# One reciprocal instead of a logarithm, an exponential and a Newton step, longer written orders, and unread products on TensorE

**Profile.** One profiled execution on the slowest core, in us unless ns is written; L12 is line 12 of the kernel. 1 busy time (PEld: TensorE's weight loads), 2 busy tenths in 40 slices (PEclk: granted clock), 3 DMA queues, 4 the chain that ended last, 5 costly groups with the idle time before them and its releaser, 6 DMA issues.

```text
span 1005.0 us, 16322 instructions
## 1 busy us (share of the span) xinstructions
PE 948.9 (94%) x6340; PEld 862.1 (86%) x6340; DVE 636.4 (63%) x1084; ACT 560.8 (56%) x897; POOL 38.1 (4%) x76
## 2 busy tenths in 40 slices
PE   0779999998999989999999999999999999999998
...
DVE  6899989749868778687644675444445444444443
ACT  7889688647675677685634774224333243332322
...
PEclk9799999998999999999999999999999999999999
...
GB/s 218 175 165 150 144 80 117 58 95 138 21 157 66 59 174 20 68 119 11 113 18 1 168 139 56 1 1 63 1 64 0 1 64 1 29 35 1 32 0 33
DMA packets 35683, 71.69 MB, mean 71 GB/s; under 512 B 4208, under 2 KB 20720, under 8 KB 35568
## 3 DMA queue, kind: packets, MB, share of 16 engines
...
## 4 chain that ended last, share of the span: by engine, by line
PE 76%; DVE 9%; issue 4%; ACT 4%; DMA 4%; SPq 1%; POOL 0%; ACTq 0%; DVEq 0%; POOLq 0%
PE acc L1149 12%; PE hps L1129 11%; PE acc L1151 11%; PE acc L1150 11%; PE hps L1130 11%; PE hps L1131 11%; PE aps L1109 3%; PE aps L1080 3%; DMA qT<-t_a 2%; PE aps L1102 2%; DMA kT<-t_c 1%; ACT L671 1%; PE aps L1084 1%; DVE t_b L894 1%; DMA sides<-sides_dram 1%
## 5 line engine op out<-in xcount | busy, mean ns | idle before, releaser
L777 ACT ACTIVATE sp<-hps 128x512 f32<-128x512 f32 x96 | 57.5, 599 | 224.6 <-PE hps L1131 224.6
L1000 DVE TENSOR_SCALAR gh<-sp 128x512 fp32r<-128x512 f32 x96 | 41.0, 427 | 203.0 <-PE acc L1151 203.0
L989 DVE SCALAR_TENSOR_TENSOR sp<-hps,sp 128x384 f32<-128x384 f32 (+1 forms) x224 | 135.9, 608 | 40.5 <-ACT sp L770 31.3
L1149 PE MATMUL acc<-gh,wb_h 128*128 128x384 f32 x384 | 134.0, 349 | 4.1 <-ACT y_sb L787 2.7
L1151 PE MATMUL acc<-gh,wb_l 128*128 128x384 f32 x384 | 129.3, 337 | 0.0
L1150 PE MATMUL acc<-gl,wb_h 128*128 128x384 f32 x384 | 129.2, 336 | 0.0
L1149 PE MATMUL acc<-gh,wa_h 128*128 128x512 f32 x288 | 112.0, 389 | 0.0
L1150 PE MATMUL acc<-gl,wa_h 128*128 128x512 f32 x288 | 112.0, 389 | 0.0
L1151 PE MATMUL acc<-gh,wa_l 128*128 128x512 f32 x288 | 112.0, 389 | 0.0
L764 ACT ACTIVATE sp<-hps 128x384 f32<-128x384 f32 x128 | 62.4, 488 | 61.4 <-PE hps L1131 57.8
L998 DVE CAST gh<-sp 128x384 fp32r<-128x384 f32 x128 | 45.4, 355 | 70.9 <-PE acc L1151 70.1
...
## 6 DMA issues: line engine op xcount, KB each, us to landing
...
```

The source lines that it names most:

```text
L989: V.scalar_tensor_tensor(whole, hps[g % 3][:, 0:width(u)], 0.0, whole, ALU.max, ALU.add).then_inc(g_sum, 1)
L1149: MM(ps, w_h[:, f, d, :], gh[:, g % 2, 0:n], start=f == 0, stop=False)
```

**Timings so far.**

- median of 3 executions: 1009.23 us (1008.48 to 1009.39)
- the profiled execution: 1006.76 us, its span 1005.0 us
- TensorE (PE) busy: 948.9 us, 94%
- VectorE (DVE) busy: 636.4 us, 63%
- ScalarE (ACT) busy: 560.8 us, 56%
- GpSimd (POOL) busy: 38.1 us, 4%
- mean granted TensorE clock: 0.985

**Task.**

```python
mag = np.sqrt(a_re * a_re + a_im * a_im)
scale = np.minimum(mag, 0.999) / (mag + 1e-06)
a_re_n, a_im_n = (a_re * scale, a_im * scale)
for t in range(S):
    ar, ai = (a_re_n[:, :, t, :, None], a_im_n[:, :, t, :, None])
    new_re = ar * S_re - ai * S_im
    new_im = ar * S_im + ai * S_re
    S_re, S_im = (new_re + k_t v_t^T, new_im)
    y[:, :, t] = q_t S_re
x = y as [3072, 384]
h = x @ w_in;   x = (max(h, 0) + log1p(exp(-|h|))) @ w_out
h = x @ w2_in;  out = where(h > 0, h, exp(min(h, 0)) - 1) @ w2_out
```

**Modification.** Angle of the decay. Before: |re| (`abs_re`), its Ln and Exp(-x) as a first 1/|re| on ScalarE, one Newton step on VectorE (`r`, `t`, `s`), an arctangent, and three operations (`sgn`, `h1`, `h2`) for the half turn of a negative real part. After: `safe_re` (re + tiny) on ScalarE, `half` (0.5 or -0.5 where re is negative), `inv_re` (a reciprocal on VectorE, in place), `t` (capped reciprocal times im), the arctangent, and `h1` as one product with a constant. Orders: the written lists reach to the end of unit 3 instead of unit 1, and the table starts behind them; the constants are the first load of the list behind those of the decays. TensorE: instead of 18 products of two constant tiles (`warm.18`) once `qc.0` is done, 12 products of a constant tile that VectorE sets at its start, then one product behind each of 40 VectorE operations of the first three passes, and 2 between the items of chunks 0 to 2. Nothing reads their results.

```diff
-PREP_DVE = {"r": -0.33, "t": 0.33, "s": 1.0, "sq": 2.0, "sgn": 2.67, "h1": 3.33, "h2": 4.0, "mc": 4.0, "pscan": 4.67, ...
+PREP_DVE = {"half": -0.33, "inv_re": 0.0, "t": 0.67, "sq": 2.0, "h1": 3.33, "mc": 4.0, "pscan": 4.67, ...
-PREP_ACT = {"abs_re": -2.0, "ln_re": -1.5, "inv_re": -1.0, "sq_re": 0.5, ...
+PREP_ACT = {"safe_re": -1.0, "sq_re": 0.5, ...
-FIRST_UNITS = 2
+FIRST_UNITS = 4
-PREP_START = {3: (18.5, 0.55), 4: (34.5, 0.65), 5: (48.0, 1.0), 6: (62.5, 0.9)}
-CHUNK_START = {3: (35.5, 3.0), 4: (49.5, 3.8), 5: (65.0, 3.8), 6: (81.5, 3.8)}
+PREP_START = {5: (38.5, 0.75), 6: (65.0, 1.05)}
+CHUNK_START = {5: (71.0, 2.0), 6: (83.5, 3.1)}
 FIRST_DVE = """
-sq.0 mc.0 r.0 t.0 s.0 lscan.0 sq.1 clamp.0 sgn.0 h1.0 lcarry.0 least.0 bad.0 h2.0 qd.0 pscan.0 mc.1 ...
+sq.0 mc.0 lscan.0 sq.1 half.0 clamp.0 inv_re.0 mc.1 half.1 t.0 half.2 inv_re.1 inv_re.2 t.1 lcarry.0 least.0 bad.0 h1.0 t.2
+pscan.0 qd.0 ...
+hi.5 W inv_re.4 lo.5 W add.6 t.4 ...
 FIRST_ACT = """
-sq_re.0 abs_re.0 sq_im.0 ln_re.0 ln_w.0 inv_re.0 sq_re.1 inv_mag.0 ln_eps.0 sq_im.1 TRIG atan.0 EXP exp_up.0 ...
+sq_re.0 sq_im.0 ln_w.0 sq_re.1 inv_mag.0 ln_eps.0 safe_re.0 sq_im.1 safe_re.1 sq_re.2 ln_w.1 sq_im.2 exp_up.0 safe_re.2 TRIG
+atan.0 EXP ...
 FIRST_PE = """
-warm.18 S0.0 S1.0 T0.0 T1.0 Y0.0 G0.0 S0.1 ...
+fill.12 fill.0.sq fill.0.mc fill.0.lscan fill.1.sq ... fill.2.pscan S0.0 S1.0 fill.2 T0.0 T1.0 fill.2 Y0.0 fill.2 G0.0 S0.1 ...
 FIRST_SP = """
-W qk.0 W const v.0 v.1 v.2 W W W qc.0 qs.0 a.1 ...
+const qk.0 W W v.0 v.1 v.2 W a.1 qc.0 qs.0 W ...
...
-                    last = A(z, a_r, ACT.Abs)
-                elif what == "ln_re":
-                    ...
-                    last = A(x, z, ACT.Ln, bias=tiny[:, 0:1])
-                elif what == "inv_re":
-                    last = A(x, x, ACT.Exp, scale=-1.0)
+                    last = A(x, a_r, ACT.Identity, bias=tiny[:, 0:1])
...
                 elif what == "atan":
-                    last = A(x, z, ACT.Arctan, scale=-1.0)
+                    last = A(x, x, ACT.Arctan)
...
-                if what == "r":
-                    last = TT(z, z, x, ALU.mult)
+                if what == "half":
+                    last = STT(z, x, 0.0, c_sides[...][:, :, t0:t0 + t], ALU.is_lt, ALU.mult)
+                elif what == "inv_re":
+                    last = V.reciprocal(x, x)
                 elif what == "t":
-                    last = TT(x, a_i, x, ALU.mult)
-                elif what == "s":
-                    last = STT(z, z, 2.0, x, ALU.subtract, ALU.mult)
+                    last = STT(x, x, 1.0 / TINY, a_i, ALU.min, ALU.mult)
-                elif what == "sgn":
-                    last = TS(z, a_r, 0.0, -1.0 / np.pi, ALU.is_lt, ALU.mult)
                 elif what == "h1":
-                    last = STT(x, z, 0.5 / np.pi, x, ALU.add, ALU.mult)
-                elif what == "h2":
-                    last = STT(z, z, -np.pi / 2, c_sides[...][:, :, t0:t0 + t], ALU.mult, ALU.mult)
+                    last = TS(x, x, 0.5 / np.pi, None, ALU.mult)
...
+            V.memset(state[:, 0:2 * P], 0.5).then_inc(spare_set, 1)
...
-            def warm_up(n):
-                pe.wait_ge(prep[0], dve_n("qc", 0))
+            def fill(n, after=None):
+                if after is not None:
+                    pe.wait_ge(prep[after[0]], dve_n(after[1], after[0]))
                 for i in range(n):
-                    MM(hps[0][:, 0:P], c_ident[:, :], c_upto[:, :], start=True, stop=True)
-            pe.wait_ge(const_loaded, 48)
+                    MM(hps[0][:, 0:P], filler[:, 0:P], filler[:, P:2 * P], start=True, stop=True)
+            filler = state[:, 0:2 * P]
+            pe.wait_ge(spare_set, 1)
...
-    arrays["sides"] = np.tile(np.array([1.0, -1.0], np.float32), (P, TU // 2))
+    arrays["sides"] = np.tile(np.array([0.5, -0.5], np.float32), (P, TU // 2))
```

More of the change, by code:

```diff
@@ L53 @@
 W_ORDER = [0, 1, 8, 2, 9, 3, 10, 4, 11, 5, 12, 6, 13, 7, 14, 15]
-DVE_OPS = ["r", "t", "s", "sq", "sgn", "h1", "h2", "mc", "pscan", "wrap1", "wrap2", "pcarry", "lscan", "clamp", "lcarry",
-           "least", "bad", "qd", "kd", "qc", "qs", "kc", "ks"]
-ACT_OPS = ["abs_re", "ln_re", "inv_re", "sq_re", "sq_im", "atan", "ln_w", "inv_mag", "ln_eps", "exp_up", "exp_down", "abs_turn", "cos", "sin"]
+DVE_OPS = ["half", "inv_re", "t", "sq", "h1", "mc", "pscan", "wrap1", "wrap2", "pcarry", "lscan", "clamp", "lcarry", "least", "bad", "qd", "kd", "qc", "qs", "kc", "ks"]
+ACT_OPS = ["safe_re", "sq_re", "sq_im", "atan", "ln_w", "inv_mag", "ln_eps", "exp_up", "exp_down", "abs_turn", "cos", "sin"]
 def pass_of(c):
@@ L91 @@
 SLOTS = HD // SLOT
-PREP_DVE = {"r": -0.33, "t": 0.33, "s": 1.0, "sq": 2.0, "sgn": 2.67, "h1": 3.33, "h2": 4.0, "mc": 4.0, "pscan": 4.67, "wrap1": 5.67,
+PREP_DVE = {"half": -0.33, "inv_re": 0.0, "t": 0.67, "sq": 2.0, "h1": 3.33, "mc": 4.0, "pscan": 4.67, "wrap1": 5.67,
             "wrap2": 6.33, "pcarry": 6.34, "lscan": 7.0, "clamp": 8.0, "lcarry": 8.01, "least": 8.02, "bad": 8.03, "flag": 9.0,
             "qd": 9.01, "kd": 9.67, "qc": 11.33, "qs": 12.0, "kc": 12.33, "ks": 13.0}
-PREP_ACT = {"abs_re": -2.0, "ln_re": -1.5, "inv_re": -1.0, "sq_re": 0.5, "sq_im": 1.0, "atan": 2.0, "ln_w": 3.0, "inv_mag": 4.5,
+PREP_ACT = {"safe_re": -1.0, "sq_re": 0.5, "sq_im": 1.0, "atan": 2.0, "ln_w": 3.0, "inv_mag": 4.5,
             "ln_eps": 5.0, "exp_up": 8.5, "exp_down": 9.0, "abs_turn": 10.0, "cos": 10.5, "sin": 10.51}
-FIRST_UNITS = 2
+FIRST_UNITS = 4
 FIRST_STEPS = FIRST_UNITS * FT
-PREP_START = {3: (18.5, 0.55), 4: (34.5, 0.65), 5: (48.0, 1.0), 6: (62.5, 0.9)}
-CHUNK_START = {3: (35.5, 3.0), 4: (49.5, 3.8), 5: (65.0, 3.8), 6: (81.5, 3.8)}
+PREP_START = {5: (38.5, 0.75), 6: (65.0, 1.05)}
+CHUNK_START = {5: (71.0, 2.0), 6: (83.5, 3.1)}
 ITEMS = {("S", 0): 0.0, ("S", 1): 0.14, ("T", 0): 0.27, ("T", 1): 0.41, ("Y", 0): 0.59, ("G", 0): 0.77}
@@ L145 @@
 FIRST_DVE = """
[L146 to L157, removed]
@@ L158 @@
-hi.27 lo.27 qd.5 qc.5 add.28 hi.28 add.29 hi.29 lo.28 add.30 lo.29 add.31 hi.30 lo.30 hi.31 lo.31 add.32 hi.32 lo.32 add.33 G0.8
+sq.0 mc.0 lscan.0 sq.1 half.0 clamp.0 inv_re.0 mc.1 half.1 t.0 half.2 inv_re.1 inv_re.2 t.1 lcarry.0 least.0 bad.0 h1.0 t.2
+pscan.0 qd.0 wrap1.0 kd.0 wrap2.0 pcarry.0 lscan.1 h1.1 clamp.1 kc.0 sq.2 lcarry.1 least.1 bad.1 qc.0 pscan.1 qs.0 mc.2 wrap1.1
+ks.0 qd.1 wrap2.1 kd.1 pcarry.1 lscan.2 h1.2 clamp.2 kc.1 pscan.2 lcarry.2 least.2 bad.2 wrap1.2 qc.1 qd.2 wrap2.2 S0.0 qs.1
@@ new lines @@
+pcarry.2 kd.2 S1.0 flag.0 ks.1 W qc.2 kc.2 Y0.0 ks.2 qs.2 G0.0 S0.1 half.3 S1.1 flag.1 W sq.3 W inv_re.3 W Y0.1 mc.3 G0.1 t.3 S0.2
+flag.2 W S1.2 W lscan.3 clamp.3 h1.3 Y0.2 pscan.3 lcarry.3 least.3 bad.3 W wrap1.3 wrap2.3 add.0 pcarry.3 kd.3 hi.0 G0.2 lo.0 qd.3
+add.1 add.2 hi.1 hi.2 lo.1 lo.2 kc.3 qc.3 qs.3 add.3 hi.3 W lo.3 add.4 ks.3 hi.4 lo.4 add.5 half.4 hi.5 W inv_re.4 lo.5 W add.6
+t.4 hi.6 lo.6 W add.7 hi.7 h1.4 lo.7 add.8 W sq.4 hi.8 lo.8 pscan.4 S0.3 flag.3 add.9 S1.3 add.10 hi.9 add.11 W mc.4 lo.9 hi.10
@@ new lines @@
+lo.10 W W lscan.4 W clamp.4 Y0.3 G0.3 wrap1.4 S0.4 add.12 lcarry.4 least.4 bad.4 S1.4 hi.11 lo.11 kd.4 wrap2.4 Y0.4 pcarry.4 hi.12
+add.13 hi.13 G0.4 lo.12 add.14 S0.5 S1.5 lo.13 kc.4 hi.14 lo.14 Y0.5 qd.4 add.15 hi.15 qc.4 lo.15 add.16 hi.16 add.17 hi.17 ks.4
+lo.16 add.18 qs.4 lo.17 hi.18 lo.18 sq.5 add.19 hi.19 half.5 mc.5 lo.19 inv_re.5 add.20 t.5 hi.20 add.21 lo.20 lscan.5 hi.21
+add.22 hi.22 S0.6 flag.4 lo.21 clamp.5 S1.6 add.23 h1.5 pscan.5 Y0.6 lo.22 G0.6 S0.7 S1.7 hi.23 lcarry.5 least.5 bad.5 wrap1.5
@@ new lines @@
+add.24 wrap2.5 pcarry.5 kd.5 lo.23 hi.24 Y0.7 G0.7 S0.8 S1.8 add.25 lo.24 hi.25 lo.25 add.26 kc.5 ks.5 qd.5 hi.26 add.27 add.28
+hi.27 lo.26 lo.27 add.29 Y0.8 hi.28 add.30 lo.28 hi.29 lo.29 qc.5 hi.30 qs.5 lo.30 add.31 hi.31 add.32 lo.31 half.6 inv_re.6
+add.33 t.6 hi.32 lo.32 hi.33 add.34 G0.8 lo.33 sq.6 S0.9 flag.5 h1.6 add.35 mc.6 hi.34 S1.9 lo.34 pscan.6 wrap1.6 Y0.9 hi.35
+add.36 wrap2.6 G0.9 S0.10 lo.35 S1.10 lscan.6 clamp.6 hi.36 add.37 lo.36 G0.10 Y0.10 pcarry.6 lcarry.6 least.6 bad.6 hi.37 lo.37
@@ new lines @@
+kd.6 add.38 S0.11 hi.38 S1.11 qd.6 add.39 kc.6 qc.6 lo.38 add.40 hi.39 lo.39 ks.6 qs.6 hi.40 lo.40 add.41 add.42 hi.41 lo.41
+half.7 add.43 hi.42 lo.42 inv_re.7 t.7 hi.43 add.44 lo.43 Y0.11 add.45 h1.7 sq.7 hi.44 lo.44 hi.45 lo.45 mc.7 add.46 pscan.7 hi.46
+add.47 lo.46 lscan.7 hi.47 clamp.7 add.48 lo.47 lcarry.7 least.7 bad.7 hi.48 S0.12 flag.6 add.49 wrap1.7 S1.12 lo.48 wrap2.7 kd.7
+pcarry.7 Y0.12 add.50 G0.12 hi.49 S0.13 kc.7 ks.7 lo.49 hi.50 S1.13 add.51 Y0.13 add.52 lo.50 G0.13 hi.51 S0.14 lo.51 hi.52 lo.52
@@ L159 @@
+S1.14 Y0.14 add.53 add.54 hi.53 hi.54 add.55 lo.53 lo.54 add.56 qd.7 hi.55 hi.56 add.57 lo.55 hi.57 lo.56 lo.57 qc.7 add.58 hi.58
+add.59 hi.59 lo.58 add.60 add.61 lo.59 hi.60 hi.61 add.62 lo.60 hi.62 lo.61 add.63 lo.62 hi.63 lo.63 add.64 hi.64 lo.64 qs.7
+add.65 G0.14
 """.split()
 FIRST_ACT = """
-sq_re.0 abs_re.0 sq_im.0 ln_re.0 ln_w.0 inv_re.0 sq_re.1 inv_mag.0 ln_eps.0 sq_im.1 TRIG atan.0 EXP exp_up.0 abs_re.1 exp_down.0
```

(117 more changed lines are left out.)

12 lines of the change are left out of this document (5 added, 7 removed).

**Effect.** The edit cost 3.6% of the run time.

The changed kernel takes 1046.37 us (median of 4, 1043.64 to 1047.14) beside 1009.31 us for the kernel before: a ratio of 1.036 (95% interval 1.034 to 1.038). It is 37 us slower. The prediction had 996 us.

A forecast was written before the change was run, and what follows sets the result against it. TensorE was taken to set the end, through when its dense chain starts and what interrupts it. From 1009 us, 7 for the earlier start and 6 for orders and shorter preparations gave 996 us, range 984 to 1030.

The forecast's parts named there:

- The step that failed: VectorE passes: the reciprocal, priced by no row, counted as an ordinary operation, 0.55 us; three passes save 3.3 us.
- The rival: VectorE, 128x1152 passes: a reciprocal of 8 us adds 4 us before each of seven units' steps, about 1025 us; chance 0.35.
- Seven us at the start: Before TensorE's dense chain, which started at 64.5 us: shorter passes, earlier constants and full clock start it some 7 us earlier.
- the clock's three of them: First attention products on TensorE: full clock instead of 0.50 gives perhaps 3 us on the chain.
- The 2.6 us wait for the constants: VectorE's early wait for sides: loading the constants first ends these 2.6 us.
- the forecast 6: After the chain's start: written orders of units 2 and 3 filling TensorE's gap, together with shorter preparations, give 6 us.

**Why the prediction was wrong.**

**The main cause is the reciprocal on VectorE.** It takes 7.35 us for 128x1152, which the kernel does seven times, and 2.53 us for 128x384, which it does three times. With an ordinary product in its place (a multiplication by 0.02, 0.75 and 0.41 us, whose output isn't the reference's) and everything else as in the changed kernel, the time fell from 1046.4 to 997.5 us. All 49 us between the two, and so the whole loss of 37 us against the kernel before, hang on this instruction.

**The step that failed: the reciprocal was put down at the price of an ordinary operation, 0.55 us for 128x384.** No row of the trace before had one, and the prediction said so, yet took the cheap case as the likeliest. It measured 2.53 us. With it, the passes that should have saved VectorE work add some: four operations and part of a fifth go (5.4 us for 128x1152), half and the reciprocal come (1.35 + 7.35 = 8.7 us), and VectorE's busy time rises from 636.4 to 661.7 us. With the ordinary product it is 610.2 us. The kernel before had reached the inverse by a logarithm and an exponential on ScalarE and one Newton step of three operations on VectorE, 552 + 549 + 546 ns for 128x384, and the second of these, the product with the imaginary part, is still needed in the new code. No row could say so beforehand, but on VectorE that detour is cheaper than the instruction it avoids.

**The rival had the right mechanism and a sum that was too small.** This is the other road that the prediction named, with a chance of 0.35. It said that a reciprocal of 8 us would put 4 us net in front of each of seven units and give about 1025 us. The length was nearly that, and so were the seven times 4 us, where they belong: with the reciprocal in the written orders of the kernel before, VectorE worked 28.2 us more than in the kernel before and the time was 28.0 us longer (1037.3 us). But its 1025 us are, within 1, these 28 us on top of the forecast of 996 us, in which the shorter passes and the new orders stood as a gain already. In the new orders the reciprocal has to be counted from the ordinary product: it adds 52.5 us of work, and it added 48.9 us of time. The new orders, put down as a gain, cost 9 us with it (1046.4 against 1037.3 us). In TensorE's own time the 49 us are two things: 36.7 us more idle, and 12.1 us in which the same products take longer at a lower clock, 11.3 of these behind the first product of the dense block. The Trainium skill, page "VectorE: DVE Perf Modes", section "First, the fixed hardware budget", calls the reciprocal an iterative divide with a repeat count of 8. By that rule, an element costs several ordinary ones; the trace agrees in kind: from 128x384 to 128x1152 an element of the reciprocal costs (7349 - 2525) / 768 = 6.3 ns, one of a product of two tensors (1351 - 552) / 768 = 1.04 ns, six times less.

**VectorE's mean of 63% hid this.** Nearly all of the added work (52.5 us against the ordinary product) reached the end, though VectorE seems free a third of the time. Where nothing is prepared it is free: between 314.0 and 376.3 us of the changed kernel it worked 34.0 of 62.3 us and TensorE never waited, and no time was lost. Around the passes it has little room: with the ordinary product in place of the reciprocal it still worked 38.0 of the 40 us from 240 to 280 us. There is a second way besides the missing room, the length of one instruction that cannot be interrupted, since the sums that TensorE waits for stand behind it in VectorE's queue. Cutting each long reciprocal into three pieces with step operations between them gave back 9 of the 49 us (1037.5 us), and nine pieces only 4 (1042.8 us), with 6.8 us more of VectorE work for the smaller pieces. In units 4 and 5, where VectorE works 67% and 70% of the time with the ordinary product, either cut halved the loss (11.8 us to 6.5 and 5.9). In units 1 and 2, where it works 81% and 89%, 20.1 us became 16.0 and 21.6. So both ways take part; how the 49 us divide between them isn't shown, since the pieces also stood in other places.

**Seven us at the start were too many, and the clock's three of them were none.** The prediction let TensorE's dense chain start 7 us earlier, 3 of them by full clock on the attention products. With the ordinary product, the very case it assumed, the first product of that chain began at 62.0 us instead of 64.5: 2.5 us earlier. The 2.6 us wait for the constants did go. The granted clock was 0.96 and 0.89 from 36 to 48 us, where it had been 0.50, but it was 0.50 from 30 to 36 us: the scores of chunk 0, which took 2.02 us in the kernel before, took 3.75 us. The unread products are worth nothing at the end: without them the changed kernel took 1045.3 us instead of 1046.4, and with the ordinary product 996.7 instead of 997.5, all within the scatter. Without them the dense chain even started at 60.2 us, 1.8 earlier. From 26 us to that start TensorE waited there for masked scores from VectorE (3.6 us), for the load of turned k (2.2) and for ScalarE (1.2).

**The rest was about right in sum.** Given an ordinary price, 996 us was forecast and 997.5 measured; two errors offset each other, which is luck: the start gave 4.5 us less than forecast, and the steps behind it 3.4 more than the forecast 6 (11.9 - 2.5 = 9.4 us). How much of the 9.4 is the new orders and how much the shorter passes isn't shown, as no run had the ordinary product in the old orders. Three waits of TensorE in front of scores in the kernel before (8.1 us in all from 100 to 500 us), of which the longest, 5.0 us, follows the load of turned q in the critical chain, are gone with the new orders; with the reciprocal in the old ones they are still there (10.3 us). A new one has come that was not foreseen: at the joint between the lists and the table, the load for `safe_re` is issued late, ScalarE stands for 8.7 us and TensorE for 5.7 with the ordinary product, and for 8.25 and 5.2 with the reciprocal.
